# The second attention half's first piece placed among the first half's chunks

**Trace summary.** The page is one execution under the profiler, slowest core; times in us unless marked ns, Lnnn a source line. Parts: engine busy times, 40 slices in busy tenths (PEclk is TensorE's granted clock), DMA queues, the critical chain, the costliest instruction groups (busy, mean ns, idle before and its releaser), DMA issues. The chain is left out here.

```text
span 1147.0 us, 16317 instructions
## 1 busy us (share of the span) xinstructions
PE 865.0 (75%) x5628; PEld 763.1 (67%) x5628; DVE 633.2 (55%) x1203; ACT 474.5 (41%) x828; POOL 72.9 (6%) x95
## 2 busy tenths in 40 slices
PE   0223499980231599969199999499999999999998
PEld 0222389970221499954199999388888888888887
DVE  5999945437999835521776777344333333333332
ACT  5666542215677533313255556243323223233322
POOL 1000000010000001000123333100000000000000
PEclk9766589995655599989589999799999999999999
DMA  3221121121121001229196662300101001000000
GB/s 103 83 83 63 61 64 43 43 65 42 46 79 62 21 23 50 56 54 344 31 339 221 202 210 90 104 1 1 56 1 55 1 1 56 1 28 1 28 1 28
DMA packets 43318, 81.33 MB, mean 71 GB/s; under 512 B 6978, under 2 KB 26714, under 8 KB 42976
## 3 DMA queue, kind: packets, MB, share of 16 engines
q1 hardware_dynamic: 36192, 64.71, 16.6%
q0 software_dynamic: 3712, 10.81, 3.3%
q10 hardware_dynamic: 3328, 4.72, 1.5%
HBM read 68.19 MB, written 12.91 MB: 71 GB/s over the span
## 5 line engine op out<-in xcount | busy, mean ns | idle before, releaser
L512 PE MATMUL banks<-attention 128*96 128x128 f32 x384 | 81.8, 405 | 220.4 <-ACT attention L270 132.4
L512 PEld LDWEIGHTS banks<-attention 128*96 128x96 f32 x384 | 71.5, 193 | 230.0 <-ACT attention L270 140.4
L1452 PE MATMUL banks<-dense_xT,w_even 128*128 128x512 f32 x864 | 214.5, 394 | 1.4 <-DVE dense_xT L1351 1.4
L1465 PE MATMUL banks<-dense_hT,w_out_split 128*128 128x512 f32 x864 | 211.7, 390 | 0.0
L1374 DVE TENSOR_TENSOR leaky<-low,banks 128x512 f32<-128x512 f32 x96 | 66.0, 688 | 256.1 <-ACT low L1414 256.1
L1452 PEld LDWEIGHTS banks<-dense_xT,w_even 128*128 128x128 f32 x864 | 162.1, 189 | 35.0 <-DVE dense_xT L1351 1.8
L1465 PEld LDWEIGHTS banks<-dense_hT,w_out_split 128*128 128x128 f32 x864 | 162.1, 188 | 34.5 <-DVE dense_hT L1377 0.8
L1414 ACT ACTIVATE low<-banks 128x512 f32<-128x512 f32 x96 | 57.5, 598 | 271.4 <-PE banks L1452 271.4
L563 PE MATMUL banks<-attention 96*96 96x96 f32 x512 | 86.1, 250 | 0.2
L565 PE MATMUL banks<-attention 96*96 96x96 f32 x512 | 85.4, 248 | 0.0
L415 DVE TENSOR_TENSOR attention<-attention 128x192 f32<-128x192 f32 x190 | 67.8, 357 | 5.0
(11 more groups left out here) (179 smaller groups left out, 1365.6 us busy)
## 6 DMA issues: line engine op xcount, KB each, us to landing
w_raw_even<-in_moe_w SPq DMA_DIRECT2D x8, 1536.0 KB, 6.7
w_raw_odd<-in_moe_w SPq DMA_DIRECT2D x8, 1536.0 KB, 9.3
attention<-in_a_re SPq DMA_DIRECT2D x16, 288.0 KB, 2.9
attention<-in_a_im SPq DMA_DIRECT2D x16, 288.0 KB, 3.2
attention<-in_v POOLq DMA_DIRECT2D x16, 288.0 KB, 4.9
attention<-in_k SPq DMA_DIRECT2D x16, 288.0 KB, 3.8
attention<-in_q SPq DMA_DIRECT2D x16, 288.0 KB, 4.2
x_rows<-attention ACTq DMA_DIRECT2D x16, 288.0 KB, 2.6
```

The lines of the kernel that those rows point to most:

```text
L512: ins = nc.tensor.transpose(psT[n % 4][:D2, i * P:(i + 1) * P], tile[:, (j % NB) * TPB + i].rearrange("p c d -> p (c d)"), ident)
L1452: ins = nc.tensor.matmul(psH[g % 3], W_in[:, a, k, f * P:(f + 1) * P], xT[:, n % 2, b, k], start=(k == 0 and (a, b) == SPLIT[0]), stop=(k ...
L1465: ins = nc.tensor.matmul(psO[m], W_out[:, a, f, m * P:(m + 1) * P], hT[:, g % HR, b], start=(f == 0 and (a, b) == SPLIT[0]), stop=(f == KF ...
```

**Timings so far.**

| what | us |
|---|---|
| median of 3 runs (lowest, highest) | 1153.4 (1146.92, 1153.82) |
| profiled execution, its span | 1148.65, 1147.0 |
| VectorE, one step: line 415, line 421 | 0.357, 0.254 |
| VectorE, one operation of a piece on 576, on 1152 elements | 0.75, 1.35 |
| ScalarE, one of the roots (576 elements), squares (1152) | 0.68, 1.15 |
| TensorE, VectorE, ScalarE busy in the span | 865.0, 633.2, 474.5 |

**Task.**

```python
scale = np.minimum(mag, 0.999) / (mag + 1e-06)      # mag = |a|, per b, h, t, d
a_re_n, a_im_n = (a_re * scale, a_im * scale)
for t in range(S):                                  # S = 768, D = 48, B*H = 32
    ar, ai = (a_re_n[:, :, t, :, None], a_im_n[:, :, t, :, None])
    new_re = ar * S_re - ai * S_im
    new_im = ar * S_im + ai * S_re
    kv = np.einsum('bhd,bhe->bhde', k[:, :, t], v[:, :, t])
    S_re, S_im = (new_re + kv, new_im)
    y[:, :, t] = np.einsum('bhd,bhde->bhe', q[:, :, t], S_re)
```

**Modification.** The hardware loops of ScalarE and VectorE over the two halves are unrolled in Python; those of the other engines stay. The steps of `cumulate` become `step(g, s, l)`, which can be called one at a time. `grown` gets memory of its own, `turned` lies in `csq`. During the first half's chunks `t`, `ahead(t)` issues parts of the second half's first piece: on ScalarE behind the two copies to `high`, on VectorE between `low` and the wait for the swap product. The second half then begins at the twelfth step.

```diff
-    grown, turned = (temps[:D2, i * NH * D:(i + 1) * NH * D].rearrange("p (h e) -> p h e", h=NH) for i in range(2))
+    grown, turned = (t[:D2, 0:NH * D].rearrange("p (h e) -> p h e", h=NH) for t in (mem("state_grown", NH * D), csq))
...
 # ScalarE
-            with act.Fori(0, GROUPS) as g:
-                steps = counter(g * 6 * NP)
+            steps = counter()
...
+            def ahead(t):
+
+                if t == 0:
+                    squares(1, 0)
+                elif t == 1:
+                    roots(1, 0)
+                elif t == 2:
+                    squares(1, 1)
+                elif t == 3:
+                    minus_imaginary(1, 0)
+                elif t == 4:
+                    roots(1, 1)
+                elif t == 5:
+                    squares(1, 2)
+                elif t == 7:
+                    minus_imaginary(1, 1)
+                    cum_squares(1, 0)
+
+            for g in range(GROUPS):
+                if g == 0:
+                    squares(g, 0)
+                    roots(g, 0)
+                    minus_imaginary(g, 0)
+                    squares(g, 1)
                 for s in range(NP + 2):
 
                     if 1 <= s <= NP:
-                        cum_squares(s - 1)
-                        norm_recip(s - 1)
-                    if s + 1 < NP:
-                        roots(s + 1)
+                        if g == 0 or s > 1:
+                            cum_squares(g, s - 1)
+                        norm_recip(g, s - 1)
+                    if s + 1 < NP and (g == 0 or s > 0):
+                        roots(g, s + 1)
...
                         nc.scalar.copy(high[:, h], grown[:, h]).then_inc(s_gh, 1)
 
+                    if g == 0:
+                        ahead(t)
                     act.wait_ge(s_xs, g * 16 * NC + 16 * t + START)
...
 # VectorE
-            with dve.Fori(0, GROUPS) as g:
-                steps = counter(g * DVE_STEPS)
+            steps = counter()
+            made = {}
...
+            AHEAD = {3: range(0, 4), 4: range(4, 7), 5: range(7, 9), 6: range(9, 11)}
+            DONE = max(r.stop for r in AHEAD.values())
+
+            def ahead(t):
+
+                if t == 0:
+                    mag2(1, 0)
+                elif t == 2:
+                    for n in range(NORMALISE):
+                        normalise(1, 0, n)
+                for l in AHEAD.get(t, ()):
+                    step(1, 0, l)
+
+            for g in range(GROUPS):
+                if g == 0:
+                    mag2(g, 0)
+                    for n in range(NORMALISE):
+                        normalise(g, 0, n)
                 for s in range(NP):
-                    cumulate(s)
-                norm(NP - 1)
+                    for l in range(DONE if g and not s else 0, PIECE):
+                        step(g, s, l)
+                norm(g, NP - 1)
...
                     er, ei = (ET[:, m, :, t].unsqueeze(2).broadcast_to([D2, NH, D]) for m in range(2))
 
+                    if g == 0:
+                        ahead(t)
                     dve.wait_ge(s_sw, g * 2 * (NC - 1) + 2 * t + 2)
```

More of the change, by code:

```diff
@@ L80, in attention @@
     V, state = V_wide[:, :, 0:NH], state_wide[:, 0:NH]
-    assert 2 * NH * D <= 10 * W
-    grown, turned = (temps[:D2, i * NH * D:(i + 1) * NH * D].rearrange("p (h e) -> p h e", h=NH) for i in range(2))
+    grown, turned = (t[:D2, 0:NH * D].rearrange("p (h e) -> p h e", h=NH) for t in (mem("state_grown", NH * D), csq))
     high, low, swap = parts
@@ new lines, in _, with squares, roots @@
+            steps = counter()
+            def squares(g, s):
+                act.wait_ge(s_aload[s % AB], g * len(range(s % AB, NP, AB)) * 32 + 32 * (s // AB + 1))
+                act.wait_ge(s_m2, g * NP + s + START)
+                nc.scalar.activation(squared, A[:, s % AB, 1:3], ACT.Square).then_inc(s_asq, 1)
+            def roots(g, s):
+                act.wait_ge(s_m2, g * NP + s + 1 + START)
+                act.wait_ge(s_scale, g * NP + s + START)
+                nc.scalar.activation(e, m2, ACT.Ln).then_inc(s_act, 1)
+                act.wait_ge(s_act, steps(1))
+                nc.scalar.activation(r0, e, ACT.Exp, scale=-0.5).then_inc(s_act, 1)
+                nc.scalar.activation(e, e, ACT.Exp, scale=0.5).then_inc(s_act, 1)
+                act.wait_ge(s_act, steps(1))
+                nc.scalar.activation(r2, r0, ACT.Square)
+                act.wait_ge(s_act, steps(1))
+                nc.scalar.activation(e, e, ACT.Ln, bias=epsilon).then_inc(s_act, 1)
+                act.wait_ge(s_act, steps(1))
+                nc.scalar.activation(e, e, ACT.Exp, scale=-1.0).then_inc(s_act, 1)
+                act.wait_ge(s_act, steps(1))
+                nc.scalar.activation(e, e, ACT.Copy, scale=CAP * 1e-6, bias=-CAP).then_inc(s_rs, 1)
@@ new lines, in minus_imaginary, with cum_squares, norm_recip @@
+            def minus_imaginary(g, s):
+                act.wait_ge(s_an, g * NP + s + 1)
+                nc.scalar.mul(A[:, s % AB, 0], A[:, s % AB, 2], -1.0).then_inc(s_mi, 1)
+            def cum_squares(g, s):
+                act.wait_ge(s_cum, g * NP + s + 1 + START)
+                act.wait_ge(s_norm, g * NP + s + START)
+                nc.scalar.activation(csq, cum[:, s % 2].rearrange("p l c d -> p (l c d)"),
+                                     ACT.Square).then_inc(s_csq, 1)
+            def norm_recip(g, s):
+                act.wait_ge(s_norm, g * NP + s + 1 + START)
+                act.wait_ge(s_kq, g * NP + s + START)
+                nc.scalar.activation(w0, n2, ACT.Ln).then_inc(s_act, 1)
+                act.wait_ge(s_act, steps(1))
+                nc.scalar.activation(w0, w0, ACT.Exp, scale=-1.0).then_inc(s_nrec, 1)
@@ new lines, in copy_transposes @@
+            def copy_transposes(g, s):
+                for j in range(2 * NB):
+                    n = 2 * NB * s + j
+                    act.wait_ge(s_tr, g * TR + n + 1 + START)
+                    l0 = s * PIECE + (j % NB) * TPB
+                    out = (QTn if j < NB else KTn)[:, :, l0:l0 + TPB]
+                    src = psT[n % 4][:D2].rearrange("p (l n) -> p n l", l=TPB)
+                    nc.scalar.copy(out, src).then_inc(s_ev, 1)
+            def ahead(t):
[14 more added lines that the diff above has]
+                    cum_squares(1, 0)
@@ L276, in _ @@
+            for g in range(GROUPS):
[4 more added lines that the diff above has]
+                    squares(g, 1)
                 for s in range(NP + 2):
                     if 1 <= s <= NP:
-                        cum_squares(s - 1)
-                        norm_recip(s - 1)
-                    if s + 1 < NP:
-                        roots(s + 1)
-                    if s >= 2:
-                        copy_transposes(s - 2)
@@ L285, in _ @@
[L285 to L288, removed]
+                        if g == 0 or s > 1:
[3 more added lines that the diff above has]
+                        roots(g, s + 1)
+                    if s >= 2:
+                        copy_transposes(g, s - 2)
+                    if s + 1 < NP and (g == 0 or s > 0):
+                        minus_imaginary(g, s + 1)
@@ L289, in _ @@
+                    if s + 2 < NP and (g == 0 or s > 0):
+                        squares(g, s + 2)
                 n = 2 * NB * NP
@@ L313, in _ @@
                     act.wait_ge(s_yc, g * 2 * NC + 2 * t + 2 + START)
-                    act.dma_start(xv[t, :, bass.ds(g * BG, BG)], xo).then_inc(s_xs, 16)
+                    act.dma_start(xv[t, :, g * BG:(g + 1) * BG], xo).then_inc(s_xs, 16)
             act.wait_ge(s_xs, 16 * GROUPS * NC + START)
@@ L320, in _ @@
                 dve.sem_inc(n, START)
-            with dve.Fori(0, GROUPS) as g:
-                steps = counter(g * DVE_STEPS)
[L324 to L343, removed]
-                    else:
-                        dve.wait_ge(s_scale, g * NP + s + 1 + START)
-                        nc.vector.tensor_tensor(A[:, s % AB, 1:3], A[:, s % AB, 1:3], u.unsqueeze(1).broadcast_to([P, 2, W]),
-                                                ALU.mult).then_inc(s_an, 1)
@@ new lines, in _, with mag2, normalise @@
+            steps = counter()
+            made = {}
+            def mag2(g, s):
+                dve.wait_ge(s_asq, g * NP + s + 1)
+                nc.vector.scalar_tensor_tensor(m2, sqr, 1e-30, sqi, ALU.max, ALU.add).then_inc(s_m2, 1)
+            def normalise(g, s, n):
+                if n == 0:
+                    dve.wait_ge(s_rs, g * NP + s + 1)
+                    nc.vector.tensor_tensor(u, m2, r2, ALU.mult).then_inc(s_dve, 1)
+                elif n < 3:
+                    dve.wait_ge(s_dve, made["u"])
+                    if n == 1:
+                        nc.vector.scalar_tensor_tensor(u, u, -3.0, r0, ALU.add, ALU.mult).then_inc(s_dve, 1)
+                    else:
+                        nc.vector.scalar_tensor_tensor(u, u, -1.0 / CAP, e, ALU.max, ALU.mult).then_inc(s_scale, 1)
@@ L387, in beside @@
```

(126 more changed lines are left out.)

**Predicted.** Chunks were taken as bound by TensorE, pieces by VectorE, with no overlap between the halves. The norm 31 us earlier, less 1 us for late roots, gives 30 us off 1153.4 and 1148.65, averaged: 1121 us, range 1113 to 1130.

**Outcome.** Run time went down by 2.8%.

The kernel after takes 1117.85 us (median of 4 runs, 1115.9 to 1118.32), beside 1150.86 us of the kernel before in the same comparison (1146.92 to 1153.82). The ratio is 0.9719, 95% interval 0.9701 to 0.9737: 2.81% faster, some 33 us. The profiled execution has a span of 1115.8 us where before had 1147.0.

What follows compares the result with a forecast made beforehand.

Steps and rivals of the forecast that it cites:

- The room in the chunks: First half's chunks: VectorE waits up to 4.5 us per chunk for the swap product; added work fits, chunks keep their length.
- the largest portion: Most work put into one first-half chunk on VectorE: four operations of normalising, 3.6 us.
- The next portion: VectorE work in one first-half chunk: four steps of 0.61 us with a magnitude and a copy, 3.4 us.
- ScalarE's roots: Seven roots, 4.8 us, before two output copies in the chunks; TensorE needs those copies only in the next chunk.
- the way to the other side: Added work delays states or masks; TensorE waits 4.5 us in seven chunks, clock falls: 1153 us; within 1%: 0.03.
- The sum: Between the halves: reciprocal norm at 255.5 us against 286.63, 31 us earlier; from there pieces run as before.
- The term that was wrong: Second half's third piece: roots come a little late, 1 us taken off the 31 us gain.

**Why the prediction was right.**

**The cause of the gain.** Before, the second half's roots, normalising and first piece stood alone between the last mask of the first half (ending at 248.2 us) and the first use of a reciprocal norm (286.63 us), and TensorE had nothing to do once its last output was done. The kernel before, from there to that first use (columns: us; busy us and instructions of TensorE's matmuls, its weight loads, VectorE, ScalarE, GpSimd; TensorE's clock; DMA share; GB/s):

```profile
253.20:286.60 33.40, 0.00 (x0) 0.00 (x0) 20.27 (x45) 17.43 (x25) 0.98 (x1) 0.56 0.17 54
```

The change puts that work into VectorE's and ScalarE's waits among the chunks of the first half, and that first use comes at 254.91 us, 31.7 us earlier. The kernel is 33.0 us faster by the medians (1150.86 to 1117.85 us), where 30 us and a time of 1121 us were forecast.

**The room in the chunks.** The prediction held that a chunk has 4.5 us of VectorE's time, in which the largest portion, 3.6 us, fits, so that chunks keep their length. They did: 13.02 us from one state's renewal to the next, the same as before (13.02 us), TensorE busy 80.00 of 80 us from 160 to 240 us at clock 1.00, before and after, while VectorE is busy 53.93 us instead of 41.24 and ScalarE 35.50 instead of 23.61. In the fullest chunk VectorE still waits 0.86 us. The next portion, four steps with a magnitude and a copy, was put at 3.4 us and took 2.8: the first of its four steps is the copy that was counted beside them. ScalarE's roots push two output copies back, and TensorE doesn't wait for them.

That this is a bound, and not just a safe guess, was shown by putting all eleven steps, with the second piece's roots and normalising, into a single chunk: 10.4 us of work in the wait of 4.5 us. The state came 6.0 us late, TensorE waited 5.46 us, and its granted clock went from 1.00 to 0.50, that is from 2.4 to 1.2 GHz. It stayed there from 211.3 to 224 us although TensorE was busy all of that time: 32 of its products took 5.25 us, where a chunk at full clock takes 2.84 us for them. Together the one overfull chunk pushed everything behind it back by 12.1 us in the trace, and the kernel took 1128.75 us instead of 1117.85. This is the way to the other side that the prediction named: TensorE waits for late states and its clock falls. It priced this at 4.5 us in each of seven chunks, 31.5 us, which leaves nothing for the clock. In the one chunk where it was brought about, the state's delay of 6.0 us was followed by another 5.9 us at the lower clock.

The Trainium skill, "Perfetto Trace Analysis", section "Matmul Optimizations", says that the matmul engine scales its power with its use and that matmuls should follow each other in batches. The trace agrees as far as the clock shows it: that fell from 1.00 to 0.50 over a wait of 5.46 us.

**The sum.** The prediction put the first use of the norm at 255.5 us, 31 us earlier; the trace has 254.91. The order of events was as told: the twelfth step at 247.2 to 247.9, the product that needs the last output at 252.3, the norm behind the last copy. That is 0.6 us ahead of the forecast, and the chunks account for it: the first half's began 0.8 us earlier (first mask at 152.43 instead of 153.24) and its last output copy came 0.9 us earlier (252.27 instead of 253.13). Before their first mask TensorE's last transposes ran in 4.33 us where they had 5.35, at a higher granted clock (0.59 from 145 to 150 us for 0.50, then 1.00 for 0.85). The same 0.6 to 1.1 us show in the profiles of all four kernels with unrolled loops, but there is one profile of the kernel before; whether unrolling causes them stays open.

**The term that was wrong.** 1 us was taken off for roots that would reach the third piece late, a size without a row behind it. None did: the next normalising comes 5.13 us after the norm's first use, at 260.04, exactly as before (286.63 to 291.76). This 1 us and the 0.6 us of the chunks' earlier start, which the prediction didn't have, are the part of the 3 us between forecast and measurement that the traces explain; the rest is no more than the runs of one kernel differ among themselves (2.4 us after, 6.9 before).

**What the parts are worth.** The prediction gave one sum for the whole chain. With only the hardware loops unrolled and the memory parted the kernel took 1145.04 us, beside 1149.35 of the kernel before; the norm's first use came 5.0 us earlier, and 3.7 us of that lay at ScalarE's turn of the loop, where it stood 4.14 us before the second half's squares and now 0.46 us. With roots and normalising of the first piece moved as well, but not its steps, it took 1132.75 us, and the norm's first use came 17.65 us earlier: VectorE could start its steps at 247.2 us, but stood 5.1 us for the second piece's roots, which ScalarE could begin only behind the last copies. Moving the steps and the second piece's roots brings the rest, 14.1 us in the traces. So none of the three groups was free before: the loop's turn, the first piece's roots and normalising, and its steps with the next roots stood in series, and each that was taken out gave time back. Within a group nothing was parted.

**After the attention.** Little was given back later. The attention ends 32.3 us earlier (501.02 to 468.76 us), the span 31.2 us; the 1.1 us between them lie within the spread of the runs (1115.9 to 1118.32 us).

**What to carry to other kernels.**

Where two stages bound by different engines follow each other twice, the second round's start can be put into the first round's waits; its worth is read, at most, as the time from the last instruction of the bounding engine to the point where the next stage runs at its own pace. Portion it by the wait that ends last in each slot, not by the engine's average idle share: VectorE was busy 41.24 of 80 us in the chunk stage, which would promise 6.3 us in each chunk of 13, and the wait at this place gave 4.5. And a slot that is overfilled can cost more than the excess: here 6 us too much made TensorE wait, it came back at a lower clock, and about 12 us were lost.

**What was not expected of the hardware.**

At the turn of its hardware loop ScalarE stood 4.14 us before its next instruction, a wait for nothing that the profile shows; in straight code it was 0.46 us. One of the profile's two DMA queues for instructions moved 38 packets (0.31 MB) before and 27 or 28 (0.22 MB) in the kernels with the loops unrolled. That would fit code that is loaded again at the turn, but no run shows that ScalarE waited for it. And with all eleven steps in one chunk, behind one wait of 5.46 us, TensorE's granted clock was 0.50 from 211.3 to 224 us, busy all that time; the chunk took 18.90 us from one renewal of the state to the next (209.82 to 228.72) instead of 13.02, 5.9 us more, about as much as the wait itself. The Trainium skill, "TensorE: Matmul & The Clock Gate", section "Part 1: The HAM clock gate (the "warmup" mystery)", says that the throttled state is the default and that activity releases it. The stretch from 224 to 228 us agrees: the clock came back to 0.92 there with TensorE busy throughout. Why it came back only then, no run here shows.
